# The x combinations of each layer's second pass: loaded ready split from DRAM, not computed again

## What was changed

In the first pass of each layer all of `x_hi` and `x_lo` (3.67 MB per tile) goes to two DRAM arrays at step 12 of the tile. In the second pass ("staged") VectorE and ScalarE do no x work. GpSimd issues two DMAs for each product slot, of 256 KB each, from the fp32 arrays to the fp32r tiles (a cast), after the last use of the slot in the tile before; TensorE waits for both. The plain x store of the first layer and the x loads of both second passes are gone. GpSimd's weight sums, which ran as soon as their data came, now stand at fixed steps among these DMAs.

```diff
-X_LOAD_AT, X_STORE_AT, Y_STORE_AT, PART_LOAD_AT = 11, 53, 20, 28
+X_LOAD_AT, X_STORE_AT, Y_STORE_AT, PART_LOAD_AT = 11, 12, 20, 28
+X_PART_AT = {46: 1, 47: 6, 49: 2, 50: 7, 52: 5, 54: 4, 56: 3}
...
+    parts_hi, parts_lo = (nc.dram_tensor(n, (2, TILES, P, 7, 2 * HALF), F32, kind="Internal").ap()
+                          for n in ("x_parts_hi_scratch", "x_parts_lo_scratch"))
...
+        in_sum_at = {in_at(w - 1) + 8: w for w in range(2, W_ALL)}
...
+        def staged(g):
+
+            return g // TILES % 2 == 1
...
# sync
-            def store_x1(A):
-                sp.wait_ge(context_copied, QUADS * (A + 1))
-                sp.dma_start(x1[A], x_raw[:].rearrange("p k t -> p (k t)")).then_inc(x_stored, 16)
+            def store_x_parts(g):
+                sp.wait_ge(x_ready, 7 * (split_index(g) + 1))
+                for parts, x in ((parts_hi, x_hi), (parts_lo, x_lo)):
+                    sp.dma_start(parts[g // TILES // 2, g % TILES], x[:].rearrange("p s k t -> p s (k t)").bitcast(F32))\
+                        .then_inc(x_parts_stored, 16)
...
-                    if at == X_LOAD_AT and TILES <= g + 1 < PASSES * TILES:
+                    if at == X_LOAD_AT and 2 * TILES <= g + 1 < 3 * TILES:
                         load_x(g + 1)
+                    if at == X_STORE_AT and not staged(g):
+                        store_x_parts(g)
...
# tensor
-                    pe.wait_ge(x_ready, 7 * g + i + 1)
+                    if staged(g):
+                        pe.wait_ge(x_part_loaded[prod], 32 * (split_index(g) + 1))
+                    else:
+                        pe.wait_ge(x_ready, 7 * split_index(g) + i + 1)
...
# gpsimd
+            def load_x_part(g, prod):
+                i = X_SLOT[prod]
+                pool.wait_ge(up_ready[prod], DUETS * g)
+                pool.wait_ge(x_parts_stored, 32 * (split_index(g) + 1))
+                for parts, x in ((parts_hi, x_hi), (parts_lo, x_lo)):
+                    pool.dma_start(x[:, i].rearrange("p k t -> p (k t)"), parts[g // TILES // 2, g % TILES, :, i])\
+                        .then_inc(x_part_loaded[prod], 16)
+
             in_sums(0)
-            for w in range(1, W_ALL):
-                in_sums(w)
-                out_lo(w - 1)
-            out_lo(W_ALL - 1)
+            in_sums(1)
+            for n in range(N_ALL):
+                g, r = n // DUETS, n % DUETS
+                for i in range(ITEMS):
+                    at = ITEMS * r + i
+                    if ITEMS * n + i in in_sum_at:
+                        in_sums(in_sum_at[ITEMS * n + i])
+                    if ITEMS * n + i in out_hi_at:
+                        out_lo(out_hi_at[ITEMS * n + i])
+                    if at in X_PART_AT and g + 1 < PASSES * TILES and staged(g + 1):
+                        load_x_part(g + 1, X_PART_AT[at])
...
# scalar, in x_his (x_los of VectorE has the same new wait)
                 wait(act, up_ready[prod], DUETS * g)
+                wait(act, x_parts_stored, 32 * split_index(g))
```

More of the change, by code:

```diff
@@ L79, in dram @@
         return nc.dram_tensor(name, (TILES, P, KD * TILE), F32, kind="Internal").ap()
-    x1, part1, x2, part2 = (dram(n) for n in ("x1_scratch", "part1_scratch", "x2_scratch", "part2_scratch"))
+    part1, x2, part2 = (dram(n) for n in ("part1_scratch", "x2_scratch", "part2_scratch"))
+    parts_hi, parts_lo = (nc.dram_tensor(n, (2, TILES, P, 7, 2 * HALF), F32, kind="Internal").ap()
+                          for n in ("x_parts_hi_scratch", "x_parts_lo_scratch"))
     out_rows = out.rearrange("(t g p) d -> t p g d", g=G, p=P)
@@ L137, in build @@
         part_loaded = sem("part_loaded")
-        x_stored = sem("x_stored")
+        x_parts_stored = sem("x_parts_stored")
+        x_part_loaded = {prod: sem(f"x_part_loaded{prod}") for prod in ORDER}
         y_stored = sem("y_stored")
@@ L265, in x_source, with split_index @@
                     6: (x_sum[:, 1], 2), 4: (x_sum[:, 2], 4), 7: (x_sum[:, 3], 3)}[prod]
+        def staged(g):
+            return g // TILES % 2 == 1
+        def split_index(g):
+            return g // TILES // 2 * TILES + g % TILES
         def x_work(table, n, i):
             g, at = n // DUETS, ITEMS * (n % DUETS) + i
-            if g > 0 and at + ITEMS * DUETS in table:
+            if g > 0 and not staged(g) and at + ITEMS * DUETS in table:
                 return g, table[at + ITEMS * DUETS]
-            if g + 1 < PASSES * TILES and at in table:
+            if g + 1 < PASSES * TILES and not staged(g + 1) and at in table:
                 return g + 1, table[at]
@@ L295, in load_out @@
                 sp.dma_start(out_raw[:].rearrange("p b c -> p (b c)"), w_out[w]).then_inc(out_loaded, 16)
-            def store_x1(A):
-                sp.wait_ge(context_copied, QUADS * (A + 1))
-                sp.dma_start(x1[A], x_raw[:].rearrange("p k t -> p (k t)")).then_inc(x_stored, 16)
-            def load_x(g):
[L302 to L308, removed]
+            def store_x_parts(g):
[3 more added lines that the diff above has]
+                        .then_inc(x_parts_stored, 16)
+            def load_x(g):
+                sp.wait_ge(x_ready, 7 * split_index(g))
+                sp.wait_ge(y_stored, 16 * (TILES + g % TILES + 1))
+                sp.dma_start(x_raw[:].rearrange("p k t -> p (k t)"), x2[g % TILES]).then_inc(x_loaded, 16)
             def load_part(g):
@@ L332, in _ @@
             load_quad(1, 1)
-            store_x1(0)
             for n in range(N_ALL):
@@ L354, in _ @@
                                 load_quad(A + 1, v - 2)
-                        if at == X_STORE_AT:
-                            store_x1(A)
             last = PASSES * TILES - 1
@@ L361, in _ @@
             sp.wait_ge(y_stored, 16 * (last + 4))
-            sp.wait_ge(x_stored, 16 * TILES)
+            sp.wait_ge(x_parts_stored, 64 * TILES)
         @block.tensor
@@ L555, in quad_copy @@
                     act.wait_ge(x_ready, 7 * A)
-                    act.wait_ge(x_stored, 16 * A)
                 nc.scalar.activation(x_block(v // 2, v % 2), context_at(A, v), ACT.Copy).then_inc(context_copied, 1)
@@ L562, in x_his @@
                 if sums:
-                    act.wait_ge(x_summed, 4 * g + sums)
+                    act.wait_ge(x_summed, 4 * split_index(g) + sums)
                 elif g < TILES:
@@ L566, in x_his @@
                 else:
-                    act.wait_ge(x_loaded, 16 * (g - TILES + 1))
+                    act.wait_ge(x_loaded, 16 * (g % TILES + 1))
                 wait(act, up_ready[prod], DUETS * g)
+                wait(act, x_parts_stored, 32 * split_index(g))
                 nc.scalar.activation(x_hi[:, i], src, ACT.Copy).then_inc(x_hi_ready, 1)
@@ L699, in x_sums @@
                 else:
-                    dve.wait_ge(x_loaded, 16 * (g - TILES + 1))
-                wait(dve, x_ready, 7 * g)
+                    dve.wait_ge(x_loaded, 16 * (g % TILES + 1))
+                wait(dve, x_ready, 7 * split_index(g))
                 if prod == 5:
@@ L704, in x_sums @@
                 elif prod == 6:
-                    dve.wait_ge(x_summed, 4 * g + 1)
+                    dve.wait_ge(x_summed, 4 * split_index(g) + 1)
                     a, b = x_block(1, 1), x_sum[:, 0]
@@ L709, in x_sums @@
                 else:
-                    dve.wait_ge(x_summed, 4 * g + 2)
+                    dve.wait_ge(x_summed, 4 * split_index(g) + 2)
                     a, b = x_block(1, 0), x_sum[:, 1]
@@ L722, in x_los @@
                 i = X_SLOT[prod]
-                dve.wait_ge(x_hi_ready, 7 * g + i + 1)
+                dve.wait_ge(x_hi_ready, 7 * split_index(g) + i + 1)
+                wait(dve, x_parts_stored, 32 * split_index(g))
                 nc.vector.tensor_tensor(x_lo[:, i], x_source(prod)[0], x_hi[:, i], ALU.subtract).then_inc(x_ready, 1)
@@ L851, in _ @@
                         in_los(in_lo_at[ITEMS * n + i])
-                    if g + 1 < PASSES * TILES:
+                    if g + 1 < PASSES * TILES and not staged(g + 1):
                         for prod in (X_SUM_ATTENDED if g + 1 < TILES else X_SUM_LOADED).get(at, ()):
```

## The program it belongs to

```python
h = x @ w_in                       # 512 -> 2048
g = s * maximum(h, 0) ** 2 + b     # first layer
x = g @ w_out                      # 2048 -> 512
h = x @ w_in2
g = h - tanh(h)                    # second layer
out = g @ w_out2
```

## The kernel as it stood

| what | time |
|---|---|
| profiled execution | 1149.85 us, span 1148.1 us |
| TensorE busy (PE) | 1100.0 us, 96% |
| VectorE busy (DVE) | 761.3 us, 66% |
| ScalarE busy (ACT) | 498.8 us, 43% |
| GpSimd busy (POOL) | 110.3 us, 10% |
| VectorE `x_lo`, line 724 | 66.2 + 50.6 us, x168, 691 and 703 ns each |
| VectorE `x_sum`, line 712 | 35.0 + 33.5 us, x96, 730 and 698 ns each |
| ScalarE `x_hi`, line 569 | 59.4 + 45.0 us, x168, 620 and 625 ns each |
| DMA | 112.74 MB, mean 98 GB/s |

### One profiled run, no edit

One profiled execution on the slowest core, in us unless ns is written; L12 is line 12 of the kernel. 1 busy time (PEld: TensorE's weight loads), 2 busy tenths in 40 slices (PEclk: granted clock), 3 DMA queues, 4 the chain that ended last, 5 costly groups with the idle time before them and its releaser, 6 DMA issues. The chain is left out here.

```text
span 1148.1 us, 23764 instructions
## 1 busy us (share of the span) xinstructions
PE 1100.0 (96%) x9504; PEld 973.8 (85%) x9504; DVE 761.3 (66%) x1440; ACT 498.8 (43%) x1225; POOL 110.3 (10%) x132
## 2 busy tenths in 40 slices
PE   3699999999999999999999999999999999999998
PEld 3578888888888889999988899899988899899997
DVE  3667576767678776676678766566667666676664
ACT  4556455545455434334345344343345434233332
POOL 2142000000015300000014400000014200000000
PEclk9989999999999999999999999999999999999999
DMA  8244434334232420221132320110122321321211
GB/s 297 107 153 165 167 108 161 129 130 148 79 116 78 162 102 35 85 111 37 74 129 74 129 74 1 74 74 9 67 92 74 129 74 38 111 80 37 105 70 42
DMA packets 29822, 112.74 MB, mean 98 GB/s; under 512 B 3216, under 2 KB 3344, under 8 KB 22800
## 3 DMA queue, kind: packets, MB, share of 16 engines
q1 hardware_dynamic: 29424, 111.16, 27.2%
q10 hardware_dynamic: 288, 0.07, 0.0%
HBM read 79.76 MB, written 31.46 MB: 97 GB/s over the span
## 5 line engine op out<-in xcount | busy, mean ns | idle before, releaser
L434 PE MATMUL h_ps<-x_hi,up_hi 128*128 128x256 f32 x1344 | 388.8, 289 | 17.2 <-DVE u L729 5.5
L436 PE MATMUL h_ps<-x_hi,up_lo 128*128 128x256 f32 x1344 | 381.6, 284 | 0.0
L435 PE MATMUL h_ps<-x_lo,up_hi 128*128 128x256 f32 x1344 | 381.5, 284 | 0.0
L434 PEld LDWEIGHTS h_ps<-x_hi,up_hi 128*128 128x128 f32 x1344 | 257.2, 191 | 51.0 <-DVE t_sb L733 6.0
L435 PEld LDWEIGHTS h_ps<-x_lo,up_hi 128*128 128x128 f32 x1344 | 257.7, 192 | 16.5
L436 PEld LDWEIGHTS h_ps<-x_hi,up_lo 128*128 128x128 f32 x1344 | 257.3, 191 | 0.0
L453 PE MATMUL acc_ps<-g_hi,down_hi 128*128 128x512 f32 x384 | 153.5, 400 | 1.5 <-DVE g_lo L778 1.5
L454 PE MATMUL acc_ps<-g_lo,down_hi 128*128 128x512 f32 x384 | 152.0, 396 | 0.0
L457 PE MATMUL acc_ps<-down_hi,g_hi 128*128 128x512 f32 x384 | 151.4, 394 | 0.5 <-DVE g_lo L775 0.5
L458 PE MATMUL acc_ps<-down_lo,g_hi 128*128 128x512 f32 x384 | 151.5, 395 | 0.0
L455 PE MATMUL acc_ps<-g_hi,down_lo 128*128 128x512 f32 x384 | 150.2, 391 | 0.0
(11 more groups left out here) (95 smaller groups left out, 1555.1 us busy)
## 6 DMA issues: line engine op xcount, KB each, us to landing
qkv_sb<-qkv_in SPq DMA_DIRECT2D x88, 320.0 KB, 4.2
x_raw<-x_scratch SPq DMA_DIRECT2D x18, 1024.0 KB, 4.8
part_scratch<-y SPq DMA_DIRECT2D x12, 1024.0 KB, 3.8
y<-part_scratch SPq DMA_DIRECT2D x12, 1024.0 KB, 4.8
in_raw<-w_up_in SPq DMA_DIRECT2D x16, 512.0 KB, 3.5
out_raw<-w_down_in SPq DMA_DIRECT2D x16, 512.0 KB, 4.8
x_scratch<-x_raw SPq DMA_DIRECT2D x6, 1024.0 KB, 7.7
x_scratch<-y SPq DMA_DIRECT2D x6, 1024.0 KB, 3.8
```

The source lines that it names most:

```text
L434: pe.matmul(h, wh, xh, start=(k == 0 and prod in OPENS), stop=False, skip_group_check=True)
L435: pe.matmul(h, wh, xl, start=False, stop=False, skip_group_check=True)
L436: mm = pe.matmul(h, wl, xh, start=False, stop=(k == 1), skip_group_check=True)
```

## A guess before measuring

The prediction took TensorE to bound the kernel wherever the change acts. It gave 1151 us: minus 3 at the weight changes, plus 2 in the first pass, plus about 3 of small misses; range 1144 to 1180.

## On the chip

The edit cost 0.99% of the run time.

The kernel after takes 1160.86 us (median of 4 runs, 1160.1 to 1162.51), against 1149.17 us for the kernel before on the same chip (4 runs): a ratio of 1.0099, with a 95% interval from 1.0087 to 1.0112. The span of the profiled execution went from 1148.1 to 1158.3 us, so 10.2 us are to be found in the traces.

The account below looks back on a forecast made before the run.

Parts of the forecast that it names:

- the three outcomes: For the whole kernel's time: faster, chance 0.30; within 0.2%, chance 0.22; slower, chance 0.48.
- Minus 3 us for the x work that VectorE and ScalarE are spared: At the weight changes: TensorE's waits for VectorE, 2.8 and 1.5 us, return perhaps half to all, 2 to 4 us.
- Plus 2 us for the store in the first pass: First pass: the store just leaves attention loads enough time, except in the first tile, where 1 to 3 us are lost.
- Plus 3 us for loads that miss their moment by a little in each staged tile: Second pass: 3.67 MB per tile fits 16.8 us or just misses; about 3 us of small misses in all.

## Review

### Why the prediction was right in range and direction, and wrong in its terms

The forecast was 1151 us with a range from 1144 to 1180, slower as the likeliest of the three outcomes; the kernel took 1160.86 us, 11.7 us more than before. Of its three terms one was right and two were mis-sized, and these two costs came by other ways than the forecast had thought; that their signs were right is no proof of its reasons.

**Minus 3 us for the x work that VectorE and ScalarE are spared: right.** The forecast read it from TensorE's idle time in the tiles where the weights change (2.8 and 1.5 us), since in a steady tile TensorE is busy for all of 42.0 us. With five of six stores and all loads left out, so that of the change little but the missing work stays, the kernel took 1146.78 us, 3.0 us less than before, and all of it came in those two tiles. VectorE's 75 us less of busy time bought nothing elsewhere.

**Plus 2 us for the store in the first pass: it cost 7, by another way than was thought.** The forecast watched the attention data, which share a queue with the store, and found them just in time. They were in time: TensorE waited for them only in the first 13 us. What was late is, by all that the traces show, TensorE's own instruction stream. In two of the twelve stores of 3.67 MB, some 10 us each, the next 16 KB packet of the instruction queue started only 9.2 and 6.1 us after the store's first; TensorE stood still for 3.5 and 1.4 us at a matmul without a wait, and went on 1.4 us after the packet had landed. Behind the longer stall it ran at 0.50 of its clock (1.2 GHz). With five of six stores left out the kernel took 1153.82 us, the loads still there; with the same bytes stored in seven pieces spread over the tile, 1155.14 us, and the stalls were gone. With the burst kept, but in rows of 2 KB instead of 14 KB, it took 1159.96 us. So it is the store in one burst that costs, neither its bytes nor (but for some 1.5 us against the kernel before, within the intervals) the width of its rows. The Trainium skill ("DMA: Bandwidth & Descriptors", section "SWDGE vs HWDGE vs iDMA") says that a DMA engine goes round its internal queues and changes between them at the boundaries of packets, which preferably have no more than 4,096 B. By that, 2 KB rows should let the instruction packet through sooner. With them it started 8.0 and 5.8 us after the store's first packet instead of 9.2 and 6.1, so the width made little difference here, and the measurement decides.

**Plus 3 us for loads that miss their moment by a little in each staged tile: they cost 7, in two tiles only.** In the ten steady tiles all loads landed in time; TensorE waited once for one in the whole kernel, at the second layer's weight change:

```profile
PE h_ps L447 <- DMA x_lo<-x_parts_lo_scratch: 1.0, 1, 1.0
```

The forecast asked whether the queue is fast enough, and in the steady tiles it was. What it didn't ask is what else the engine that issues the loads has to do. At the weight changes GpSimd also makes the sums and the low parts of the new weights. Its timeline around the first weight change of the kernel after, and VectorE's beside it:

```profile
367.17 0.59 POOL L535 DMA_DIRECT2D x_hi<-x_parts_hi_scratch  x1
367.69 0.60 POOL L535 DMA_DIRECT2D x_lo<-x_parts_lo_scratch  x1
368.24 4.34 POOL L527 TENSOR_TENSOR down_lo<-out_raw,down_hi 128x256 fp32r<-128x256 f32 x4
...
367.88 2.44 DVE L794 SCALAR_TENSOR_TENSOR t_sb<-t_sb,sb_sb 128x512 f32<-128x512 f32 x1 [0.76 <-ACT t_sb L619]
...
370.57 1.43 DVE L745 TENSOR_TENSOR up_lo<-in_raw,up_hi 128x1024 fp32r<-128x1024 f32 x1
371.92 1.48 DVE L747 TENSOR_TENSOR up_lo<-in_sum,up_hi 128x768 fp32r<-128x768 f32 x1
373.32 0.74 DVE L807 SCALAR_TENSOR_TENSOR g_lo<-t_sb,sb_sb,g_hi 128x512 fp32r<-128x512 f32 x1
```

The same place with the loads left out and the stores kept:

```profile
366.08 2.83 POOL L525 TENSOR_TENSOR down_lo<-out_raw,down_hi 128x256 fp32r<-128x256 f32 x4 [1.66 <-ACT down_hi L564]
...
369.39 0.75 DVE L791 SCALAR_TENSOR_TENSOR t_sb<-t_sb,sb_sb 128x512 f32<-128x512 f32 x1 [0.76 <-ACT t_sb L616]
...
370.39 1.21 DVE L742 TENSOR_TENSOR up_lo<-in_raw,up_hi 128x1024 fp32r<-128x1024 f32 x1
371.53 0.95 DVE L744 TENSOR_TENSOR up_lo<-in_sum,up_hi 128x768 fp32r<-128x768 f32 x1
372.40 0.74 DVE L804 SCALAR_TENSOR_TENSOR g_lo<-t_sb,sb_sb,g_hi 128x512 fp32r<-128x512 f32 x1
```

Ten DMA issues of 0.5 to 0.7 us each, 5.4 us together, push GpSimd's four subtractions back, onto VectorE's work for the next product. One VectorE instruction takes 2.44 us instead of 0.75, the next ones 1.43 and 1.48 instead of 1.21 and 0.95; from the start of the first to that of `g_lo` 5.4 us pass instead of 3.0, and TensorE stands 1.9 us. The timeline of TensorE in the kernel after shows what follows:

```profile
371.95 0.28 PE L449 MATMUL h_ps<-x_hi,up_lo 128*128 128x256 f32 x1
374.12 0.63 PE L466 MATMUL acc_ps<-g_hi,down_hi 128*128 128x512 f32 x1 [1.88 <-DVE g_lo L807]
...
375.40 0.41 PE L447 MATMUL h_ps<-x_hi,up_hi 128*128 128x256 f32 x1
```

The matmuls take 0.63 and 0.41 us where they take 0.40 and 0.28 at full clock; over the tile the granted clock is 0.96. The Trainium skill ("SBUF — State Buffer", section "Who interferes with whom") says that a VectorE instruction with two inputs in SBUF contends with a GpSimd instruction that reads SBUF. The trace agrees: the slow line reads `t_sb` twice, and takes 2.44 us beside GpSimd's subtractions and 0.75 us clear of them. With GpSimd's weight work moved ahead of four of its load issues, the slow instructions went, but TensorE waited 6.0 us for the loads behind, and the kernel took 1163.82 us. Left out altogether, the loads give back about 7 us (1153.57 us without them). In the second layer's tile the clock stays at 1.00: of TensorE's 3.4 us idle there, 1.6 are the wait for `g_lo`, 1.0 the wait for a load, and 0.8 are there without the loads too.

**The main cause, outright:** the x work that was taken away was off TensorE's path but for 3.0 us, and what was put in its place came onto the path at two points: a store of 3.67 MB in one burst that holds back TensorE's instruction stream at two places where it waits for no data (6.8 us, with the slow clock behind the first), and the loads, which GpSimd has to issue among its own work at the weight changes, so that VectorE's work and the last loads come late (7.0 us). -3.0 + 6.8 + 7.0 = +10.8 us, against 11.7 measured. The two costs are shown by leaving out five of six stores, and the loads. That it is GpSimd's time through which the loads cost is read from the timelines; the run that moved its weight work ahead agrees, but it gained nothing.

What stays open: why the instruction packets come late beside the store although they have a queue of their own, and why in other tiles one got through while a store was under way. The stall comes in the two tiles in which TensorE had started over 500 instructions since the packet before; that it then had none left is an inference, and no record names the contents of the 16 KB packets.

### What to carry to other kernels

When TensorE is busy for all of a tile, count only the idle time that the row of the stretch shows as the most that freed engines can give back. A transfer on another queue isn't free because its data are in time: look for stalls at instructions that wait for nothing and for the instruction queue's packets just before they end, and spread a burst of several MB in pieces over the time that it has. Before giving an engine DMAs to issue, count its issue time (here 0.55 us each) in the busiest tile, not in the mean one.

### What the runs showed of the hardware that was not expected

- Beside two of twelve bursts of 3.67 MB on one hardware queue the instruction queue's next packet started only 9.2 and 6.1 us after the burst's first, and TensorE stalled 3.5 and 1.4 us; rows of 2 KB instead of 14 KB left 2.8 and 1.4 us, pieces of 512 KB left none. All eight stalls of this kind, in four kernels, ended 1.4 to 1.5 us after a packet of the instruction queue had landed.
- TensorE idle for 1.9 us at the first weight change was followed by some 3.5 us at half its clock (matmuls of 0.63 instead of 0.40 us), so that this wait cost about twice its length. It isn't so behind every wait: after 2.8 us idle (the store in 2 KB rows) and after 1.6 us (the second layer's weight change) the clock stayed at 1.00.
- GpSimd's DMAs with a cast, of 256 KB each, took 0.55 us of GpSimd to issue and 4.8 to 5.4 us (medians) to land; 14 of them per tile fitted into the 16.8 us that a steady tile leaves them.
